# Seven half-size products per block pair in the first layer of the second expert

### What is the reference?

```python
def _moe_ref(x, w1, w2, w3, w_out):        # x: 2304 x 512
    a = x @ w1
    b = x @ w2                             # both 2304 x 1024
    h = a * b @ w3
    return h @ w_out                       # 2304 x 512

def _moe2_ref(x, w_in, w_out):             # w_in 512 x 2048, w_out 2048 x 512
    h = x @ w_in
    g = h * (1.0 / (1.0 + np.exp(-h)))
    return g @ w_out
```

### What was edited?

The chunk becomes 768 tokens, in two halves of 384. For each pair of feature blocks (i and i + 8), h is a 2 x 2 block matrix: two feature blocks by two halves of the tokens, from two halves of the 512 inputs. It is made from seven products (Strassen's, in Winograd's form) instead of eight: VectorE makes four sums of the weights' quarters for each pair and four of the tokens' quarters for each chunk, and seven sums of products for each pair. Each operand, sums included, is split into hi and lo as before. Weights of both layers are loaded, summed and split pair by pair, for each chunk anew. The output of a pair (12 parts of three matmuls) is added into six PSUM banks during the next pair; products have two banks. The last four `u` jobs of the tail move into the first pair. The loop over chunks becomes 24 pairs in a row. The core of the diff:

```diff
-    CH = 256
+    CH = 768
+    NH = CH // 2
     CHUNKS = B * S // CH
+    PAIRS = KG // 2
...
+    A11, A12, S3, A22, S1, S2, S4 = range(7)
+    B11, B21, B22, T3, T1, T2, T4 = range(7)
+    A21, B12 = S3, T3
+    PRODUCTS = {"P1": (A11, B11), "P2": (A12, B21), "P6": (S2, T2), "P5": (S1, T1),
+                "P7": (S3, T3), "P3": (S4, B22), "P4": (A22, T4)}
+    POOL_LO, DVE_LO = (B21, T2, T3), (B11, T1, B22, T4)
+    OUT_TILES = {C11: (0, 1, 2), C22: (3, 4, 5), C12: (3, 4, 5), C21: (0, 1, 2)}
+    SUMS = {"C11": ("P2", U1, C11), "U2": ("P6", U1, U2), "U4": ("P5", U2, U4), "C22": ("P7", U4, C22),
+            "U3": ("P7", U2, U3), "C12": ("P3", U4, C12), "C21": ("P4", U3, C21)}
+    BANK_READ = {"P1": (-1, "C12"), "P2": (-1, "C21"), "P5": (0, "C11"), "P7": (0, "U2"), "P3": (0, "U4"), "P4": (0, "U3")}
...
+    def product_bank(g, name):
+        return tr_ps[:, (product_turn(g, name) - 1) % 2, 0:NH]
...
+    def sp_pair(sp, g):
+        c, i = divmod(g, PAIRS)
+        if 0 < g <= LAST_PAIR - 2:
+            sp_reload_wf(sp, g)
+        if i == 1 and c > 0:
+            sp_store_out(sp, c - 1)
+        if g + 2 <= LAST_PAIR:
+            sp.wait_ge(woq_hi_made, g + 1)
+            sp.wait_ge(woq_lo_made, g + 1)
+            sp_load_wof(sp, g + 2)
+        if i == 1 and c < CHUNKS - 1:
...
             sp_load_u(sp, c + 1)
...
+    def pe_product(pe, g, name):
+        c, i = divmod(g, PAIRS)
+        a, b = PRODUCTS[name]
+        if name == "P1":
+            pe.wait_ge(wq_hi_made, g + 1)
+            pe.wait_ge(wq_lo_made, g + 1)
+        if name == "P6":
+            pe.wait_ge(p1_made, g + 1)
+        else:
+            back, read_by = BANK_READ[name]
+            since(pe, sum_made, sum_turn(g + back, read_by))
...
+        hi, lo = wq_hi[g % 2], wq_lo[g % 2]
+        for j in range(2):
+            for n, (w, x) in enumerate(((hi, uo_hi), (hi, uo_lo), (lo, uo_hi))):
+                last = nc.tensor.matmul(product_bank(g, name), w[:, a, j, :], x[:, b, j, :],
+                                        start=(j == 0 and n == 0), stop=(j == 1 and n == 2))
+        last.then_inc(product_ready, 1)
...
+    def pe_out(pe, g, part):
...
+        for k, (x, w) in enumerate(((g_hi, woq_hi), (g_hi, woq_lo), (g_lo, woq_hi))):
+            last = nc.tensor.matmul(out_bank(tt), x[g % 2][:, quarter, n * P:(n + 1) * P], w[:, g % 2, m, :],
+                                    start=(opens and k == 0), stop=(closes and k == 2))
+        last.then_inc(out_tile, 1)
+    AFTER = {"P2": (0, 3), "P5": (3, 6), "P3": (6, 9), "P4": (9, 12)}
+    def pe_pair(pe, g):
...
+        for name in PRODUCTS:
+            pe_product(pe, g, name)
+            if g == 0 and name in AFTER:
+                pe_job(pe, TAIL, ("u", 1, AFTER[name][0] // 3))
+            if g > 0 and name in AFTER:
+                for part in range(*AFTER[name]):
+                    pe_out(pe, g - 1, part)
...
+    def act_pair(act, g):
+        c, i = divmod(g, PAIRS)
+        remake = i == PAIRS - 1 and c < CHUNKS - 1
+        closing = i == 0 and c > 0
+        act_p1(act, g)
+        if g > 0:
+            act_g_hi(act, g - 1, C21)
+        if g < LAST_PAIR:
+            act_w_hi(act, g + 1)
+        act_sig(act, g, C11)
+        act_wo_hi(act, g)
...
+        act_g_hi(act, g, C11)
+        if remake:
+            for slot in (B11, B21, T2, T1):
+                act_u_hi(act, c + 1, slot)
...
+        act_sig(act, g, C22)
+        act_sig(act, g, C12)
...
+        act_g_hi(act, g, C22)
+        act_g_hi(act, g, C12)
...
+        act_sig(act, g, C21)
...
+    def dve_w_lo(dve, g):
+        dve.wait_ge(wq_hi_made, g + 1)
+        nc.vector.tensor_tensor(wq_lo[g % 2][:, :, :, :], w_f[g % 2][:, :, :, :], wq_hi[g % 2][:, :, :, :].bitcast(F32),
+                                ALU.subtract).then_inc(wq_lo_made, 1)
...
+    def dve_sum(dve, g, name):
+        product, part, to = SUMS[name]
+        dve.wait_ge(product_ready, product_turn(g, product))
...
+        nc.vector.tensor_tensor(target, product_bank(g, product), part_sb[:, part, :], ALU.add).then_inc(sum_made, 1)
...
+    def dve_pair(dve, g):
...
+        dve_sum(dve, g, "C11")
+        if sums:
+            dve_w_sum(dve, g + 2, S1)
+            dve_w_sum(dve, g + 2, S3)
+        if g < LAST_PAIR:
+            dve_w_lo(dve, g + 1)
+        dve_sum(dve, g, "U2")
+        dve_sum(dve, g, "U4")
+        dve_gate(dve, g, C11)
+        if sums:
+            dve_w_sum(dve, g + 2, S2)
+            dve_w_sum(dve, g + 2, S4)
+        if remake:
+            dve_u_lo(dve, c + 1, B11)
+            dve_u_lo(dve, c + 1, T1)
+        dve_sum(dve, g, "C22")
+        dve_sum(dve, g, "U3")
+        dve_sum(dve, g, "C12")
+        dve_gate(dve, g, C22)
+        dve_gate(dve, g, C12)
...
+        dve_sum(dve, g, "C21")
+        dve_gate(dve, g, C21)
...
+    def pool_pair(pool, g):
...
+        if g > 0:
+            pool_g_lo(pool, g - 1, C21)
+        if remake:
+            pool_u_lo(pool, c + 1, B21)
+        pool_wo_lo(pool, g)
+        pool_g_lo(pool, g, C11)
...
+        pool_g_lo(pool, g, C22)
+        pool_g_lo(pool, g, C12)
```

More of the change, by code:

```diff
@@ L105, in build_kernel @@
     w34_lo, _ = place("w34_lo", [P, KF, DM], F32R)
-    g_hi, e = place("g_hi", [P, KG, CH], F32R, B0)
-    g_lo, _ = place("g_lo", [P, KG, CH], F32R, e)
+    u_f, e = place("u_f", [P, 7, 2, NH], F32, B0)
+    o_sb = []
+    for n in range(5):
+        tile, e = place(f"o_sb{n}", [P, DM], F32, e)
+        o_sb.append(tile)
+    assert e <= at[0]
     C0 = at[0]
@@ L196, in build_kernel @@
     w3t_hi_made, w34_hi_made = sem("w3t_hi_made"), sem("w34_hi_made")
[L197 to L202, removed]
+    wf_landed, wof_landed = [sem("wf_landed0"), sem("wf_landed1")], [sem("wof_landed0"), sem("wof_landed1")]
+    ws_made, wq_hi_made, wq_lo_made = sem("ws_made"), sem("wq_hi_made"), sem("wq_lo_made")
+    woq_hi_made, woq_lo_made = sem("woq_hi_made"), sem("woq_lo_made")
+    uf_landed, ut_made, uo_hi_made = sem("uf_landed"), sem("ut_made"), sem("uo_hi_made")
+    uo_lo_dve, uo_lo_pool = sem("uo_lo_dve"), sem("uo_lo_pool")
+    product_ready, p1_made, sum_made = sem("product_ready"), sem("p1_made"), sem("sum_made")
+    sig_made, gate_made = sem("sig_made"), sem("gate_made")
     g_hi_made, g_lo_made = sem("g_hi_made"), sem("g_lo_made")
-    o_ready, o_copied = sem("o_ready"), sem("o_copied")
-    o_stored = [sem("o_stored0"), sem("o_stored1")]
+    out_tile, o_copied_act, o_copied_dve = sem("out_tile"), sem("o_copied_act"), sem("o_copied_dve")
+    o_stored = sem("o_stored")
     def dense_jobs():
@@ L343, in halves, with sum_turn, product_turn, raw_u @@
         return ap.rearrange("p (a n) -> p a n", a=2)
+    A11, A12, S3, A22, S1, S2, S4 = range(7)
[3 more added lines that the diff above has]
+                "P7": (S3, T3), "P3": (S4, B22), "P4": (A22, T4)}
+    PRODUCT_TURN = {name: n + 1 for n, name in enumerate(PRODUCTS)}
+    SPLIT_TURN = {slot: n + 1 for n, (_, slot) in enumerate(PRODUCTS.values())}
+    POOL_LO, DVE_LO = (B21, T2, T3), (B11, T1, B22, T4)
+    C11, C22, C12, C21 = range(4)
+    OUT_TILES = {C11: (0, 1, 2), C22: (3, 4, 5), C12: (3, 4, 5), C21: (0, 1, 2)}
+    TILE_DONE = {3: 7, 4: 8, 5: 9, 0: 10, 1: 11, 2: 12}
+    ACT_TILES, DVE_TILES = (3, 5, 1), (4, 0, 2)
+    U1, U2, U4, U3 = range(4)
+    SUMS = {"C11": ("P2", U1, C11), "U2": ("P6", U1, U2), "U4": ("P5", U2, U4), "C22": ("P7", U4, C22),
+            "U3": ("P7", U2, U3), "C12": ("P3", U4, C12), "C21": ("P4", U3, C21)}
+    SUM_TURN = {name: n + 1 for n, name in enumerate(SUMS)}
+    BANK_READ = {"P1": (-1, "C12"), "P2": (-1, "C21"), "P5": (0, "C11"), "P7": (0, "U2"), "P3": (0, "U4"), "P4": (0, "U3")}
+    def sum_turn(g, name):
+        return 7 * g + SUM_TURN[name]
+    def product_bank(g, name):
+        return tr_ps[:, (product_turn(g, name) - 1) % 2, 0:NH]
+    def product_turn(g, name):
+        return 7 * g + PRODUCT_TURN[name]
+    def raw_u(c):
+        return uo_raw if c == 0 else u_f
     def sp_until(sp, *waits):
@@ L439, in sp_load_u, with sp_load_wf, sp_reload_wf, sp_load_wof @@
     def sp_load_u(sp, c):
-        if not (fixed(c) and c == 0):
-            sp_until(sp, (u_hi_made, c), (u_lo_made, c))
-        sp.dma_start(u_raw[:, :, :], u_dram[:, :, bass.ds(c * CH, CH)].rearrange("t p n -> p t n")).then_inc(u_landed, 16)
+        to = raw_u(c)
+        for slot, kt, half in ((B11, 0, 0), (T3, 0, 1), (B21, 2, 0), (B22, 2, 1)):
+            first_token = c * CH + half * NH
+            sp.dma_start(to[:, slot, :, :],
+                         u_dram[kt:kt + 2, :, first_token:first_token + NH].rearrange("t p n -> p t n")).then_inc(uf_landed, 16)
+    def sp_load_wf(sp, g):
+        i = g % PAIRS
+        for n, slot in ((i, A11), (i + PAIRS, A21)):
+            sp.dma_start(w_f[g % 2][:, slot:slot + 2, :, :].rearrange("p a j n -> p (a j) n"),
+                         w_in[:, n * P:(n + 1) * P].rearrange("(t p) n -> p t n", p=P)).then_inc(wf_landed[g % 2], 16)
+    def sp_reload_wf(sp, g):
```

(269 more changed lines are left out.)

118 lines of the change are left out of this document (86 added, 32 removed).

### What did one profiled run look like?

How to read it: one execution, slowest core, us unless ns; L and a number is a source line. 1 busy time by engine, 2 the same in 40 slices (tenths; PEclk the granted TensorE clock), 3 DMA queues, 4 the chain that set the end, 5 groups by cost and what they waited for, 6 DMA issues and landing times.

```text
span 1105.7 us, 22500 instructions
## 1 busy us (share of the span) xinstructions
PE 1064.1 (96%) x7680; PEld 1009.5 (91%) x7680; DVE 551.0 (50%) x1478; ACT 529.3 (48%) x1224; POOL 549.9 (50%) x869
## 2 busy tenths in 40 slices
PE   5988899999999999999999899999999999999998
PEld 4887888999999999999999899989899899898997
DVE  6777777768677777677776321332112122121120
ACT  6666667666666666576665432314123132141230
POOL 6566658656657666576575212554133142241431
PEclk9999999999999999999999999999999999999999
DMA  6334321212121212121310400500100001001000
GB/s 187 86 85 114 83 68 39 56 50 56 34 72 29 62 44 57 44 62 29 77 29 23 169 17 24 194 11 30 39 9 28 26 12 38 9 28 38 9 10 20
DMA packets 84296, 58.00 MB, mean 52 GB/s; under 512 B 63472, under 2 KB 72176, under 8 KB 83696
## 3 DMA queue, kind: packets, MB, share of 16 engines
q1 hardware_dynamic: 84208, 56.88, 18.6%
HBM read 38.27 MB, written 9.44 MB: 43 GB/s over the span
## 4 chain that ended last, share of the span: by engine, by line
PE 87%; DVE 4%; issue 3%; ACT 2%; POOL 2%; DMA 1%; SPq 0%; ACTq 0%; POOLq 0%
PE tr_ps L635 18%; PE acc_ps L555 18%; PE sc_ps L618 17%; PE acc_ps L567 9%; PE acc_ps L540 6%; PE sc_ps L487 6%; PE tr_ps L501 5%; PE acc_ps L587 4%; PE acc_ps L516 2%; DVE prob L863 1%; DVE neg_max L849 1%; PE acc_ps L525 1%; PE acc_ps L542 1%; DVE w3t_lo L910 1%; POOL x_lo L1035 1%
## 5 line engine op out<-in xcount | busy, mean ns | idle before, releaser
L1055 POOL TENSOR_TENSOR g_lo<-gate,g_hi 128x256 fp32r<-128x256 f32 x144 | 107.8, 751 | 244.5 <-ACT g_hi L825 244.4
L989 POOL TENSOR_SCALAR prob<-prob,row_inv,p_add 128x576 f32<-128x576 f32 (+1 forms) x160 | 133.6, 835 | 131.5 <-DVE row_inv L878 131.5
L816 ACT ACTIVATE sig<-sc_ps 128x256 f32<-128x256 f32 x144 | 55.4, 384 | 256.4 <-PE sc_ps L618 256.4
L618 PE MATMUL sc_ps<-u_hi,wi_hi 128*128 128x256 f32 x576 | 162.1, 281 | 1.4 <-DVE gate L960 1.4
L618 PE MATMUL sc_ps<-u_lo,wi_hi 128*128 128x256 f32 x576 | 162.0, 281 | 0.0
L618 PE MATMUL sc_ps<-u_hi,wi_lo 128*128 128x256 f32 x576 | 161.8, 281 | 0.0
L555 PE MATMUL acc_ps<-x_hi,w_hi 128*128 128x288 f32 x512 | 156.1, 305 | 5.5 <-POOL x_lo L1035 3.6
L555 PE MATMUL acc_ps<-x_lo,w_hi 128*128 128x288 f32 x512 | 150.8, 294 | 0.0
L555 PE MATMUL acc_ps<-x_hi,w_lo 128*128 128x288 f32 x512 | 150.7, 294 | 0.0
L863 DVE SCALAR_TENSOR_TENSOR prob<-sc_ps,thresh,prob 128x576 f32<-128x576 f32 (+1 forms) x160 | 129.4, 809 | 19.8 <-ACT prob L662 19.7
L960 DVE TENSOR_TENSOR gate<-sc_ps,sig 128x256 f32<-128x256 f32 x144 | 61.0, 424 | 142.3 <-ACT sig L816 142.2
(11 more groups left out here) (105 smaller groups left out, 2571.1 us busy)
## 6 DMA issues: line engine op xcount, KB each, us to landing
k_st<-k_st SPq DMA_DIRECT2D x62, 144.0 KB, 2.5
u_dram<-u_sb SPq DMA_DIRECT2D x32, 144.0 KB, 1.8
u_raw<-u_dram SPq DMA_DIRECT2D x9, 512.0 KB, 3.8
out_dram<-o_sb SPq DMA_DIRECT2D x18, 256.0 KB, 2.0
qk_nat<-in_q_dram SPq DMA_DIRECT2D x32, 128.0 KB, 2.2
qk_nat<-in_k_dram SPq DMA_DIRECT2D x32, 128.0 KB, 2.4
v_raw<-in_v_dram SPq DMA_DIRECT2D x32, 128.0 KB, 2.2
w_row<-in_moe_w_dram SPq DMA_DIRECT2D x8, 512.0 KB, 4.1
```

What stands on the lines that cost most here:

```text
L618: last = nc.tensor.matmul(sc_ps[:, m // 2 % 2, m % 2, 0:CH], w[:, m * P:(m + 1) * P], x[:, kt, :], start=(kt == 0 and n == 0), stop=(kt == ...
L989: nc.gpsimd.tensor_scalar(p, p, row_inv[0:m, s % 2:s % 2 + 1], p_add[0:m, :], ALU.mult, ALU.add).then_inc(normed, 1)
L1055: nc.gpsimd.tensor_tensor(g_lo[:, m, :], gate[:, m % 2, :], g_hi[:, m, :].bitcast(F32), ALU.subtract).then_inc(g_lo_made, 1)
```

### How long did it take before?

| | before |
|---|---|
| median of 3 runs | 1106.94 us (1106.05 to 1108.08) |
| profiled execution, its own time | 1107.83 us |
| its span | 1105.7 us |
| PE busy | 1064.1 us (96%) |
| PEld, DVE, ACT, POOL busy | 1009.5, 551.0, 529.3, 549.9 us |
| granted TensorE clock | 0.995 |
| from 840 to 1090 us: PE, DVE, ACT, POOL busy | 250.00, 46.82, 69.55, 82.16 of 250 us |
| HBM, over the span | 43 GB/s |

### What was expected?

TensorE was taken to bound the kernel: about 31 us of matmuls and first-chunk waits come off, 4 us at each of two chunk changes and 2 us at the end are added, giving 1,086 us, range 1,077 to 1,102.

### What happened to the run time?

The kernel now needs 1.2% less time.

The kernel took 1093.38 us (median of 4 runs, 1091.79 to 1096.31) against 1106.95 us before, a ratio of 0.988 (95% interval 0.9855 to 0.9905): 13.6 us (1.2%) faster, where 20.9 us were forecast. The profiled execution took 1094.44 us.

The account below looks back on a forecast made before the run.

Parts of the forecast that it names:

- TensorE has one product in eight less to do: First-layer matmuls: 1,728 of 256 columns become 1,008 of 384 at about 173 ns, so 203.5 us become 174.8 us.
- the first chunk's waits: First chunk, up to its output: waiting for its weights' parts made it 24.7 us instead of 22.6; 2.1 us may go.
- The side work: Each pair: VectorE about 10 us, ScalarE 7.5, GpSimd 6.5, within TensorE's 15.4, about a microsecond of slack before the fifth product.
- The strongest way to the other side: Each pair: VectorE slows beside GpSimd, its sums come late, 17.5 us or more a pair, about 1,125 us; slower had 0.09.
- The step that failed: Pairs one and two, where the pipeline fills: no added wait was forecast, 0 us.
- The changes of chunk: Two changes of chunk: the new tokens' split is added and its loads share the weights' queue; 4 us allowed each.
- the six stores at the end: End of the kernel: 2 us allowed for six stores.

### Why was the prediction right in kind and too large in size?

The forecast was 1,086 us, 20.9 us less than before; the kernel took 1093.38 us, 13.6 less, inside the range of 1,077 to 1,102. The direction and its cause were right; one term of the sum was missing.

**The main cause: TensorE has one product in eight less to do.** The prediction said that the kernel is bound by TensorE here, that 1,728 matmuls of 256 columns become 1,008 of 384 at about 173 ns, and that this with the first chunk's waits is worth 31 us. The trace has 173 ns per matmul and 15.50 us per pair (15.4 forecast), and 29.7 us of the 414.5 us come off if waits are left out. With an eighth product's six matmuls put back into every pair, and all else as changed, the kernel took 1115.15 us instead of 1093.38: the gain of 13.6 us became a loss of about 8 against the kernel before.

**The side work fits into a pair.** The prediction said that VectorE, ScalarE and GpSimd need about 10, 7.5 and 6.5 us of a pair's 15.4. From 874.57 to 936.57 us, four pairs, they were busy 11.4, 6.9 and 7.1 us per pair (VectorE's with one sum of the new tokens, 0.95 us, in each), and TensorE had no gap. The sum that frees the fifth product's bank ended 1.9 us before that product began, where about a microsecond of slack was forecast. The strongest way to the other side, VectorE slowed by GpSimd until every pair takes 17.5 us, did not come about, though the slowing is real. These are VectorE's two kinds of work on 384 elements (min, median, max in ns), the gate from two tensors in SBUF and the sums with one tensor in PSUM:

```profile
L1205 DVE TENSOR_TENSOR gate<-h_sb,sig x96: 548/559/1635, 700.9 to 1080.4; 128x384 f32<-128x384 f32 x96
...
L1198 DVE TENSOR_TENSOR h_sb<-tr_ps,part_sb x96: 542/558/560, 690.2 to 1079.2; 128x384 f32<-128x384 f32 x96
```

Gates take up to 1,635 ns, the sums of products never more than 560. Side by side under one instruction of GpSimd (start, us, what), two sums take 1.21 us and the gate behind them 1.61:

```profile
834.06 3.73 POOL L1356 TENSOR_TENSOR woq_lo<-wo_f,woq_hi 128x1024 fp32r<-128x1024 f32 x1 [1.19 <-ACT woq_hi L945]
...
835.46 1.21 DVE L1198 TENSOR_TENSOR part_sb<-tr_ps,part_sb 128x384 f32<-128x384 f32 x2
836.59 1.61 DVE L1205 TENSOR_TENSOR gate<-h_sb,sig 128x384 f32<-128x384 f32 x1
```

What sets the product banks free is the kind that isn't slowed. The prediction had no row that told the two kinds apart, so its low chance for that way was partly luck. The Trainium skill (SBUF — State Buffer, Who interferes with whom) says that a VectorE instruction with two inputs in SBUF contends with a GpSimd instruction that reads SBUF, and that one with at most one such input, outside the two-port modes, doesn't; the trace agrees, with 1,635 and 560 ns.

**The step that failed: the first two pairs were allowed nothing and cost 10.7 us.** The prediction weighed the engines' work and their slack in a steady pair, and let the pipeline start full; of the first chunk it only counted 2.1 us of old waits as a gain. It starts empty: the loads of the second and third pair's weights are issued only 0.2 and 2.3 us after the first product starts, and the fourth's 28.7 us after it, behind four stores of `u`. VectorE stood 5.5 and 3.6 us at weight sums for a later pair whose load had not landed, and the sums that TensorE waited for stood behind them. With these weight sums moved to the end of the pair, for the first three pairs only, the time fell to 1086.93 us and pairs one and two to 37.8 us from 46.3 (35.6 without waits). The second and third pair's loads were issued no sooner there, again 0.2 and 2.3 us after the first product's start (the fourth's came 5.9 us sooner, as the stores ahead of it ended sooner). So it is the order on VectorE that cost 8.5 of the 10.7 us.

**About 2 of these 10.7 us are the clock.** After TensorE had stood for 4.9 us, the granted clock was 0.53 from 700 to 705 us, nearly the 1.2 GHz level, and twelve matmuls took 4.21 us instead of 2.08; by 705 us it was 1.00 again. With the weight sums moved there was no such wait, and the clock stayed at 1.00 from 684 to 745 us. The Trainium skill (TensorE: Matmul & The Clock Gate, What's actually happening) says that the clock has two states, 1.2 and 2.4 GHz, and that idling takes it down; the trace agrees, with 0.53 behind the wait.

**The changes of chunk were sized well, the end was not.** 4 us each were allowed, for the new tokens' split and for loads that share the queue; they cost 4.0 and 5.2 us. The allowance was not worked out, so the fit is partly luck: the waits behind it are the split's, no load stands in the chain there, and the second change has 1.2 us from the clock (0.66 from 960 to 965 us). With the first chunk's tokens used again, so that no new ones are loaded and split, the pairs ran through both changes without a wait. With only GpSimd's part of that split left out, a change cost 1.75 us: VectorE's remainders, two inputs in SBUF, took 0.95 to 1.18 us instead of up to 2.6. For the six stores at the end 2 us were allowed and 0.1 us was measured: 3.3 us from the last matmul to the end, 3.2 before, since five of the six tiles are copied out while TensorE still works.

**Where the gain went, in one line.** 29.7 us less of matmuls and waits, minus 10.7 us in pairs one and two, minus 9.2 us at two changes of chunk, plus 3.2 us from an earlier start, is the 13.0 us between the profiled spans. Of the earlier start 1.5 us are chance, from a granted clock of 0.68 from 20 to 30 us before and 1.00 after. With the weight sums moved and the first chunk's tokens used again, which takes both losses out, the kernel took 1077.06 us, and TensorE ran from the second pair to the last products without a gap.

### What carries over to other kernels?

When work on the bounding engine is traded for work on others, check three places, not one: the steady stretch, the fill of the pipeline, and each change of outer block; here the steady stretch held and the other two took back 19.9 of 29.7 us. On an engine that works in program order, preparation for a later step must not stand ahead of what the bounding engine waits for, above all where its load may not have landed. If a VectorE instruction has to run beside GpSimd and matters, feed it one operand from PSUM where the data is there anyway: here such sums took at most 560 ns, and gates of the same size from two SBUF tensors up to 1,635.
